# Linear attention and two feed-forward layers in float32r: new start addresses for the x and g buffers

**Profile.** One profiled execution on the slowest core, in us unless ns is written; L12 is line 12 of the kernel. 1 busy time (PEld: TensorE's weight loads), 2 busy tenths in 40 slices (PEclk: granted clock), 3 DMA queues, 4 the chain that ended last, 5 costly groups with the idle time before them and its releaser, 6 DMA issues.

```text
span 896.6 us, 21338 instructions
## 1 busy us (share of the span) xinstructions
PE 881.1 (98%) x9264; PEld 866.3 (97%) x9264; DVE 430.9 (48%) x637; ACT 319.9 (36%) x505; POOL 221.2 (25%) x167
## 2 busy tenths in 40 slices
PE   5899999999999999999999999999999999999998
PEld 4899999999999999999999999999999999999998
DVE  6985555555555555555437633333333333323332
ACT  3643333333333233332336533333333333333332
POOL 4783343333333333333326600000000000000000
PEclk9999999999999999999999999999999999999999
DMA  7622122121212221222313301101100110110000
GB/s 266 230 83 78 48 69 72 52 84 55 66 48 66 61 66 48 78 66 61 124 37 124 107 1 37 36 1 37 37 21 17 37 36 2 36 37 1 18 19 19
DMA packets 23998, 53.34 MB, mean 59 GB/s; under 512 B 2656, under 2 KB 3040, under 8 KB 23904
## 3 DMA queue, kind: packets, MB, share of 16 engines
q1 hardware_dynamic: 23904, 51.98, 18.1%
HBM read 42.53 MB, written 9.44 MB: 58 GB/s over the span
## 4 chain that ended last, share of the span: by engine, by line
PE 98%; DVE 1%; issue 0%; ACT 0%; DVEq 0%
PE hid L607 45%; PE acc L627 44%; PE att L680 4%; PE att L656 3%; PE att L667 1%; PE att L643 1%; DVE h_t L437 0%; PE acc L656 0%; DVE wi_lo L524 0%; PE acc L643 0%; DVE hid L501 0%; ACT act_v L332 0%; DVE qk_in L456 0%; DVE x_lo L487 0%; ACT x_hi L363 0%
## 5 line engine op out<-in xcount | busy, mean ns | idle before, releaser
L607 PE MATMUL hid<-x_hi,wi_hi 128*128 128x256 f32 x1152 | 323.8, 281 | 4.9 <-DVE wi_lo L524 3.2
L627 PE MATMUL acc<-g_hi,wo_hi 128*128 128x256 f32 x1152 | 319.7, 278 | 0.0
L607 PE MATMUL hid<-x_lo,wi_hi 128*128 128x256 f32 x1152 | 319.2, 277 | 0.0
L607 PE MATMUL hid<-x_hi,wi_lo 128*128 128x256 f32 x1152 | 319.1, 277 | 0.0
L627 PE MATMUL acc<-g_lo,wo_hi 128*128 128x256 f32 x1152 | 318.1, 276 | 0.0
L627 PE MATMUL acc<-g_hi,wo_lo 128*128 128x256 f32 x1152 | 318.0, 276 | 0.0
L607 PEld LDWEIGHTS hid<-x_hi,wi_hi 128*128 128x128 f32 x1152 | 216.9, 188 | 12.3 <-issue 9.7
L607 PEld LDWEIGHTS hid<-x_hi,wi_lo 128*128 128x128 f32 x1152 | 217.2, 189 | 0.0
L607 PEld LDWEIGHTS hid<-x_lo,wi_hi 128*128 128x128 f32 x1152 | 217.0, 188 | 0.0
L627 PEld LDWEIGHTS acc<-g_hi,wo_hi 128*128 128x128 f32 x1152 | 216.3, 188 | 0.2 <-DVE g_lo L518 0.2
L627 PEld LDWEIGHTS acc<-g_lo,wo_hi 128*128 128x128 f32 x1152 | 216.3, 188 | 0.0
(11 more groups left out here) (68 smaller groups left out, 465.5 us busy)
## 6 DMA issues: line engine op xcount, KB each, us to landing
raw<-w_dram SPq DMA_DIRECT2D x32, 384.0 KB, 4.2
a_in<-alpha_dram SPq DMA_DIRECT2D x24, 258.5 KB, 3.0
qk_in<-k_dram SPq DMA_DIRECT2D x24, 256.0 KB, 2.6
qk_in<-q_dram SPq DMA_DIRECT2D x24, 256.0 KB, 2.7
v_in<-v_dram SPq DMA_DIRECT2D x24, 256.0 KB, 2.9
x_scratch<-o_sb SPq DMA_DIRECT2D x12, 384.0 KB, 3.6
qk_in<-x_scratch SPq DMA_DIRECT2D x12, 384.0 KB, 3.4
out_dram<-o_sb SPq DMA_DIRECT2D x11, 384.0 KB, 2.6
```

The costliest lines, as they stand in the source:

```text
L607: last = nc.tensor.matmul(hid[:, G % 2, sub * PT:(sub + 1) * PT], wt[:, f, s * P:(s + 1) * P], x[:, part % 2, f, :], start=(f == 0 and n = ...
L627: last = nc.tensor.matmul(acc[:, o, 0:PT], wt[:, 2 * j + sub, o * P:(o + 1) * P], g[:, G % GB, sub * PT:(sub + 1) * PT], start=(j == 0 and ...
```

**Starting point.**

- time, median of three (lowest to highest): 898.42 us (897.98 to 898.91)
- the profiled execution, its own time: 898.43 us
- its span in the profile: 896.6 us
- granted TensorE clock, mean: 0.998
- PE busy: 881.1 us, 98%, 9,264 matmuls
- PE weight loads busy: 866.3 us, 97%
- DVE busy: 430.9 us, 48%
- ACT busy: 319.9 us, 36%
- POOL busy: 221.2 us, 25%

**Computes.**

```python
def _attn_ref(q, k, v, alpha):                 # 4 x 8 x 768 x 48
    for t in range(S):
        state = alpha[:, :, t, :, None] * state + np.einsum('bhd,bhe->bhde', k[:, :, t], v[:, :, t])
        y[:, :, t] = np.einsum('bhd,bhde->bhe', q[:, :, t], state)

def _moe_ref(x, w_in, w_out):                  # 3072 x 384 -> 2048 -> 384
    h = x @ w_in
    g = np.where(h >= 1, h, np.where(h <= -1, 0.0, (h + 1) ** 2 / 4))
    return g @ w_out

def _moe2_ref(x, w_in, w_out):                 # the same shapes
    h = x @ w_in
    g = np.maximum(0.01 * h, h)
    return g @ w_out
...
    return _moe2_ref(_moe_ref(x, ...), ...)
```

**Modification.** The two x rings become slices of one tensor `x_ring`, the two g rings slices of one tensor `g_ring`, and each buffer starts at a column given in a list (columns are 4 bytes). Sizes, order, waits and values are unchanged; all other edits are `x_hi[:, part % 2, ...]` turned into `x_hi[part % 2][:, ...]` and the like, in the functions that write or read the rings.

```diff
+X_HI, X_LO, XSPACE = (96, 896), (1696, 2496), 3264
+G_HI, G_LO, GSPACE = (24, 552, 1080, 1608), (2208, 2752, 3296, 3840), 4352
...
+        def cols(tensor, at, *shape):
+            ap = tensor[:, at:at + math.prod(shape)]
+            return ap.rearrange("p (a b) -> p a b", a=shape[0]) if len(shape) == 2 else ap
...
-        x_hi = sb("x_hi", [P, 2, KD, PT], F32R)
-        x_lo = sb("x_lo", [P, 2, KD, PT], F32R)
+        x_ring = sb("x_ring", [P, XSPACE], F32R)
+        x_hi = [cols(x_ring, at, KD, PT) for at in X_HI]
+        x_lo = [cols(x_ring, at, KD, PT) for at in X_LO]
...
-        g_hi = sb("g_hi", [P, GB, TOK], F32R)
-        g_lo = sb("g_lo", [P, GB, TOK], F32R)
+        g_ring = sb("g_ring", [P, GSPACE], F32R)
+        g_hi = [cols(g_ring, at, TOK) for at in G_HI]
+        g_lo = [cols(g_ring, at, TOK) for at in G_LO]
...
-                                                    wt[:, f, s * P:(s + 1) * P], x[:, part % 2, f, :],
+                                                    wt[:, f, s * P:(s + 1) * P], x[part % 2][:, f, :],
...
-                                                    g[:, G % GB, sub * PT:(sub + 1) * PT],
+                                                    g[G % GB][:, sub * PT:(sub + 1) * PT],
```

More of the change, by code:

```diff
@@ L4 @@
 from concourse import mybir
+import math
 P = 128
@@ L294, in lo_step @@
                     pool.wait_ge(down_done, G - GB + 1)
-                nc.gpsimd.tensor_tensor(g_lo[:, G % GB, :], g_f[:, G % 2, :], g_hi[:, G % GB, :].bitcast(F32),
+                nc.gpsimd.tensor_tensor(g_lo[G % GB][:, :], g_f[:, G % 2, :], g_hi[G % GB][:, :].bitcast(F32),
                                         ALU.subtract).then_inc(g_lo_ready, 1)
@@ L341, in hi_step @@
                     act.wait_ge(down_done, G - GB + 1)
-                nc.scalar.activation(g_hi[:, G % GB, :], g_f[:, G % 2, :], ACT.Copy).then_inc(g_hi_ready, 1)
+                nc.scalar.activation(g_hi[G % GB][:, :], g_f[:, G % 2, :], ACT.Copy).then_inc(g_hi_ready, 1)
             def k_step(n):
@@ L362, in x_step @@
                     act.wait_ge(hidden_ready, STEPS * (part - 1))
-                nc.scalar.activation(x_hi[:, part % 2, :, (n % 2) * P:(n % 2 + 1) * P],
+                nc.scalar.activation(x_hi[part % 2][:, :, (n % 2) * P:(n % 2 + 1) * P],
                                      bank(n, 0)[:, 0:KD * P].rearrange("p (k t) -> p k t", k=KD),
@@ L370, in x2_step @@
                 act.wait_ge(hidden_ready, STEPS * (part - 1))
-                nc.scalar.activation(x_hi[:, part % 2, :, :].rearrange("p k t -> p (k t)"), x2_in[:, u % 2, :],
+                nc.scalar.activation(x_hi[part % 2][:, :, :].rearrange("p k t -> p (k t)"), x2_in[:, u % 2, :],
                                      ACT.Copy).then_inc(x_hi_ready, 1)
@@ L486, in x_step @@
                 span = slice((n % 2) * P, (n % 2 + 1) * P)
-                nc.vector.tensor_tensor(x_lo[:, part % 2, :, span],
+                nc.vector.tensor_tensor(x_lo[part % 2][:, :, span],
                                         bank(n, 0)[:, 0:KD * P].rearrange("p (k t) -> p k t", k=KD),
-                                        x_hi[:, part % 2, :, span].bitcast(F32),
+                                        x_hi[part % 2][:, :, span].bitcast(F32),
                                         ALU.subtract).then_inc(x_lo_ready, 1)
@@ L493, in x2_step @@
                 dve.wait_ge(x_hi_ready, x_count(part))
-                nc.vector.tensor_tensor(x_lo[:, part % 2, :, :].rearrange("p k t -> p (k t)"),
+                nc.vector.tensor_tensor(x_lo[part % 2][:, :, :].rearrange("p k t -> p (k t)"),
                                         x2_in[:, (part - PARTS) % 2, :],
-                                        x_hi[:, part % 2, :, :].rearrange("p k t -> p (k t)").bitcast(F32),
+                                        x_hi[part % 2][:, :, :].rearrange("p k t -> p (k t)").bitcast(F32),
                                         ALU.subtract).then_inc(x_lo_ready, 1)
@@ L517, in lo_step @@
                 dve.wait_ge(down_done, G - GB + 1)
-                nc.vector.tensor_tensor(g_lo[:, G % GB, :], g_f[:, G % 2, :], g_hi[:, G % GB, :].bitcast(F32),
+                nc.vector.tensor_tensor(g_lo[G % GB][:, :], g_f[:, G % 2, :], g_hi[G % GB][:, :].bitcast(F32),
                                         ALU.subtract).then_inc(g_lo_ready, 1)
```

**Outcome.** New time over old: 1.0263, so slower.

The kernel became slower: 922.12 us (median of 4, 921.49 to 922.59) against 898.38 us (median of 4), a ratio of 1.0263 with a 95% interval of 1.0246 to 1.0281. The profiled execution took 922.46 us, its span is 920.7 us against 896.6 us before.

A forecast was written before the change was run, and what follows sets the result against it. TensorE, 98% of the chain of waits, was taken to bound the kernel. From 898.4 us, 1.2 ns less on each of 6,912 matmuls, 8 us, gave 890 us, range 876 to 902.

The forecast's parts named there:

- TensorE sets the end, and that only its rate could change: Whole kernel: TensorE makes up 98% of the chain of waits; the change moves addresses only, every matmul, wait and transfer stays.
- the rate depends on the place: All 6,912 matmuls: weight read and moving read partly clash, depending on where the operands lie; faster 0.44.
- the rival that it doesn't: All matmuls: the 15 cycles are a fixed cost whatever the address, time stays at 898.4 us; chance 0.34.
- the extra cycles: Second-layer matmuls: 271 cycles for 256 columns, 15 more than one per column.
- spreading the places removes some of it: All 6,912 matmuls: if the 15 cycles are partly a read clash, unlike places cut it, 1.2 ns a matmul, 8 us.
- a fifth of 6.3 ns or 8 us: Expected gain over 6,912 matmuls: 1.2 ns each, 8 us, where removing all 6.3 ns would give 44 us.
- The way to slower that the prediction named: The old place happens to be good; half of the matmuls pay 4.5 ns, 16 us, giving 914 us; slower 0.22.
- price of 4.5 ns: First-step starts, 19.66 to 21.54 us: 117.5 ns each, 4.5 ns above the quiet rate; charged to 3,456 matmuls, 16 us.
- The slow start of the kernel: 16 starts from 19.66 to 21.54 us, 117.5 ns each, read as TensorE disturbed by weights loaded and split beside it.
- 113.0 ns: Second layer, where nothing else runs on TensorE: time per matmul from 885 starts in 100 us, at 2.4 GHz.

**Why the prediction was wrong.**

The main cause of the outcome: the rate of this stream of matmuls, each with its own weights, depends on the distance in SBUF between the moving operand (x in the up steps, g in the down steps) and the weights, modulo 256 bytes. The kernel before had all its x and g buffers at 192. In a run that gave all buffers one common distance and changed it from one part of 256 tokens to the next, this was the one good distance of eleven: 113.5 ns a matmul, the others 117.2 to 120.0. The change left only the second x slot at it (192 and 448); the first x slot and the high buffer of every g slot lie off it, and steps with good places can be held at the slow rate by their neighbours: with the high buffers of g alone off the good distance the kernel took 923.41 us. So the second layer runs at 116.8 ns in place of 113.3, and 3.5 ns x 6,912 matmuls = 24 us; the medians differ by 23.7 us. With the kernel before and only its weights moved, by 160 bytes, the time was 921.77 us; with weights and all else moved together by 32 bytes it was 898.39 us.

- **That TensorE sets the end, and that only its rate could change, was right.** Its share of the chain stayed at 98%, instructions, waits and the granted clock of 1.00 in the second layer stayed, and the whole difference lies between the starts of matmuls: 11.6 us in the first layer, 11.9 us in the second, 0.45 us in attention.
- **That the rate depends on the place was right, and the rival that it doesn't was wrong.** The prediction set against itself that the extra cycles are a fixed cost whatever the address, which gives 898.4 us. The measurements decide against it: with the weights alone moved, 113.3 ns became 116.7 ns. The Trainium skill, "SBUF — State Buffer", section "Who interferes with whom", lists two independent read ports of TensorE, one for the moving operand and one for weight loads, and names the port pair that VectorE and GpSimd share as the only cause of contention. By that rule the distance would make no difference, and here it does; whether it is the ports that fall short, no run shows.
- **The step that failed: "spreading the places removes some of it", a fifth of 6.3 ns or 8 us.** It took the old place for an average one. Nothing in the trace bore on that, since all 6,912 pairs shared one place, and the prediction said so itself two sentences before. The old place was the best of the eleven tried, so that spreading could only lose. The way to slower that the prediction named, that the old place happens to be a good one, is what came about; it got a chance of 0.22 and a time of 914 us. Its price of 4.5 ns was near the 3.7 to 6.5 ns that the ten other distances cost over the good one, in part by luck, since it came from a step with every buffer at the good place (next point). And it gave that price to half of the matmuls; in the second layer all down steps and 7 of 16 up steps pay, 23 steps of 32.
- **The slow start of the kernel was misread.** The first step took 117.5 ns a matmul, and the prediction put that down to weights being loaded and split beside it. But with x at 192 and only the high buffers of g moved, the first step has the same work beside it (DMA share 0.92 from 19.5 to 21.7 us, against 0.93 in the kernel before) and goes over to 113 ns after its first few matmuls. Nine starts there take 1.02 us:

```profile
20.37 0.28 PE L616 MATMUL hid<-x_ring,wi_lo 128*128 128x256 f32 x1
...
21.39 0.28 PE L616 MATMUL hid<-x_ring,wi_lo 128*128 128x256 f32 x1
```

And in the kernel before, the weights of the second layer are split from 468 to 512 us, with the loads of the later ones beside it. PE from 470 to 510 us, and two of the splits, with the up step that runs beside them:

```profile
470.00:510.00 40.00, 40.00 (x356) 1.00 0.38 126
```

```profile
481.18 1.86 POOL L301 TENSOR_TENSOR wo_lo<-raw,wo_hi 128x768 fp32r<-128x768 f32 x1 [1.40 <-ACT wo_hi L153]
...
481.74 2.12 DVE L524 TENSOR_TENSOR wi_lo<-raw,wi_hi 128x768 fp32r<-128x768 f32 x1
481.75 0.28 PE L607 MATMUL hid<-x_hi,wi_lo 128*128 128x256 f32 x1
...
483.45 0.28 PE L607 MATMUL hid<-x_hi,wi_lo 128*128 128x256 f32 x1
```

15 starts in 1.70 us are 113.3 ns. So the load beside TensorE does not by itself make the 117.5 ns. With every buffer at 192 there are two rates, 113 and 118 ns, and the stream starts at the slow one: before the change the up steps 0, 3, 4, 7 and 8 have a median of 118 ns, and from step 9 on all have 113 or 114. What takes it from one to the other is not shown.

- **There was nothing to win.** The prediction counted 113.0 ns by dividing 100 us by 885 matmuls, which counts the matmuls under way at the start; by the starts it is 113.3 ns, 272 cycles for 256 columns, 16 more than one per column. None of the places tried won any of these: no run here went below 113.3 ns. The Trainium skill, "TensorE: Matmul & The Clock Gate", section "Back-to-back issue gap", gives 262 cycles for 256 columns, which is 109 ns at 2.4 GHz, as the gap of an isolated matmul; no run here shows it.

What stays open: that the two reads of TensorE clash in SBUF is the likely mechanism, as it is the weights' place against the moving operand's that matters, but no run shows the clash itself, nor why 192 is the good distance. Five multiples of 16 (48, 80, 112, 144 and 176) and all distances between the multiples were not tried, and of moves of everything together only one, by 32 bytes, was.

**What to carry to other kernels.**

Where TensorE is on the path with new weights at every matmul (shown here for float32r, 128x128 weights and 256 columns alone), treat the distance of the moving buffers from the weights as a parameter: count matmuls per 100 us in a quiet stretch, shift all moving buffers together by 32 bytes at a time over 256, and keep them all at the best place modulo 256. A distance changed by unused bytes alone cost 2.7% here, with no instruction changed; a tensor added or resized between weights and moving buffers can do the same, so pad it. Where the trace has only one value of what a change varies, it says nothing on whether that value is good.

**What the runs showed of the hardware beyond that.**

- The good distance repeats at 256 bytes: with hi buffers at 192 and lo buffers at 448 the kernel took 898.13 us, ratio 0.9998 (0.9989 to 1.0008). For the other distances no run shows such a period.
- A rate outlasts its cause. With x and g_lo at 192 and only g_hi at 32, 96, 160 and 224, half of the up steps, all of whose operands lie at 192, ran at 118 ns through all 18 matmuls, and the kernel took 923.41 us, as much as with everything spread. One kind of buffer off its place cost here what many do.
- Distance 32 gave 116.7 ns when the whole kernel kept to it, and 119.7 ns in a single part that followed one at 64, where x lay 256 bytes further on. Within that part the first two up steps, run in turn with down steps still at 64, had a median of 117 ns, and the other six 120. So off the good distance the rate is not fixed by a matmul's own distance modulo 256; whether the 256 bytes or what ran before makes the 3 ns between the two kernels is not separated.
- When x and g lie 32 bytes from the weights modulo 256, the pattern of 116 and 117 ns is the same whichever of the two was moved, with the ring tensors in one kernel and not in the other.
